# First loads reordered, zero products in TensorE's gaps, 64x64 score tiles, and one place for the softmax, in a fused attention and two-layer kernel on one core

## The chip, the cores and the metric

The kernel runs on one core of a Trainium2 chip. Its five engines (TensorE for matrix products, VectorE or DVE, ScalarE or ACT, GpSimd or POOL, and SyncE or SP, whose queue issues the transfers here) work through their own instruction lists in order and wait for each other by semaphores. The metric is the device time of one execution in microseconds (us), here the median of 3 runs.

## The reference: what is computed

Attention over q, k and v of shape (4 batches, 8 heads, 576 positions, 64) has two parts that are added. The local part lets each position look at the keys less than 4 positions away. The pooled part averages q, k and v over groups of 4 positions (576 become 144), does a full softmax attention on these, and repeats each result 4 times. The sum, as 2304 tokens of 512 features, goes through two layers in turn:

```python
out_d = sm_attn(q_d, k_d, v_d)               # pooled by 4, 144 x 144 scores
out_up = np.repeat(out_d, factor, axis=2)
scores = np.where(abs(i - j) < 4, scale * q @ k.T, -1e9)
x = out_up + softmax(scores) @ v             # 2304 x 512
h = x @ w_in;  x = (h - tanh(h)) @ w_out     # d_ff 2048
h = x @ w2_in; out = (h * cos(h)) @ w2_out
```

## The kernel before, in words

**Units of attention.** The attention is cut into 36 units, 9 in each batch. A local unit (five in a batch) covers 116 queries in two halves of 58, each half against a stretch of 64 keys. A pooled unit (four in a batch) covers 72 of the 144 pooled queries of four heads. Each unit passes through the same steps: `scores` on TensorE; `top_score` and `maximum` on DVE; `exponentials` on ACT (8 instructions for a local unit, 4 for a pooled one, each adding up its row sums); `guard`, `invert` and `normalise` on DVE; `transposes` on TensorE; `evacuate` on ACT (PSUM to SBUF); `mixes` on TensorE (probabilities times v); and `gather` on DVE, which adds the result to the token array `x`. In the trace TensorE shows each float32 product as two records, a transpose and a float32r product as one.

**Local scores.** `scores` first writes the mask into two PSUM banks with two products of the identity `eye_r` and `mask_r`, 256 columns each. Then it adds 8 products of the full array, 128 weights columns by 64 key columns. Their weights `qb` hold two heads in a block-diagonal form whose other half is zeros, so one product gives the scores of both heads. Weights are 512 KB for each local unit, half of them zeros.

**First stage.** Units 0 to 8 (four local, four pooled, one local: the first batch) run in a loop over k = 0 to 10. At step k TensorE does `scores(k)`, then `mixes(k-3)`, then `transposes(k-2)`; DVE does the maximum of unit k, then normalises unit k-1 and gathers unit k-3; ACT evacuates k-2 and exponentiates k. Four pairs of PSUM banks rotate over the units, so `scores(k)` also waits until unit k-4 is gathered. DVE sums k over groups of 4 in `pool_k` (at k = 2, all four pairs) and makes the high halves of the first weights in `hi_piece` (at k = 5 and 6). POOL does the same sums for q and v and then makes the low halves of the weights.

**Main stage.** The weights and activations of the two layers are split in a high and a low float32r part, and each product is done as three (high times high, and the two cross terms). Step s of 96 in each layer is one tile of 384 tokens and one chunk of 128 hidden features: `hidden(s)` is 12 products of 384 columns, `contract(s)` 12 more (9 of 512 columns in the second layer). `hidden` runs two steps ahead of `contract` in the first layer. Between them ACT does tanh (`tanh_of_h`) and the high part (`g_hi`), DVE h - tanh(h) (`g_of_h`) and the low part (`g_lo`). The other 27 units are threaded into the first layer by places, two to a step: a new unit starts every 5 places; its softmax is finished on DVE 2 places later (`TO_NORMALISE`), its transposes stand 3 places later, its mixes and gather 4 places later. Place 2s stands before `hidden(s+2)` and `g_of_h(s+2)`, place 2s+1 after them and before `contract(s)` and `g_lo(s+2)`.

**POOL and SP in the main stage.** POOL sums each later batch's q, k and v in 16 chunks, each through one of two small buffers, and between the chunks of batch 1 it makes the low halves of the remaining weights (`lo_of_act`; the high halves come from ACT). SP issues every transfer in one fixed order, and waits in it for buffers: the loads of q and k for a local unit wait for the scores of the earlier user of the buffer, the load of v for its mixes, and chunks stand behind those waits.

**First loads.** SP's list begins: identity, q and k of unit 0, mask, q and k of unit 1, pooled k (1152 KB), pooled q (1152 KB), v 0, q and k 2, v 1, pooled v (2 x 576 KB, 72 partitions), v 2, the first 1024 KB of w_in, and only then q and k 3, which wait for `scores(1)`.

Of the kernel before, what the change touches and what calls it, by code (L numbers as in the profile page):

```python
# [13 lines left out]
P = 128  # L14
# [23 lines left out]
MASKS = sorted(set(SHIFTS))  # L38
# [64 lines left out]
def build(nc, qx, kx, vx, qf, kf, v4, w_in, w_out, w2_in, w2_out, mask, eye, out):  # L103
    with ExitStack() as ctx:
# [5 lines left out]
        def at(name, offset, shape, dt):  # L110
# [3 lines left out]
        mask_r = ctx.enter_context(nc.sbuf_tensor("mask_r", [P, 3, 2, KW], F32R))  # L114
# [23 lines left out]
                      for name, skip, shape in (("qb", 0, [P, 1024]), ("kb", 4, [P, 512]), ("vb", 6, [P, DM])))  # L138
# [10 lines left out]
        eye_sb = at("eye_sb", 164, [P, P], F32)  # L149
        mask_sb = at("mask_sb", 164.5, [P, 3, 2, KW], F32)  # L150
# [6 lines left out]
        eye_ld, mask_ld, qf_ld, kf_ld = sem("eye_ld"), sem("mask_ld"), sem("qf_ld"), sem("kf_ld")  # L157
# [13 lines left out]
        eye_ready, mask_ready = sem("eye_ready"), sem("mask_ready")  # L171
# [3 lines left out]
        wi_split, wo_split = sem("wi_split"), sem("wo_split")  # L175
# [58 lines left out]
        TO_TRANSPOSE, TO_MIX, TO_NORMALISE = 3, 4, 2  # L234
# [6 lines left out]
        def _(sp):  # L241
# [133 lines left out]
        def _(pe):  # L375
            for s in (scored, transposed, mixed, h_done, o_done):
                pe.sem_inc(s, CREDIT)
            pe.wait_ge(eye_ready, 1)

            def keep_warm(count):  # L380
                for n in range(count):
                    MM(ps[:, 7, 0:P], eye_f, eye_f, start=True, stop=True)

            def scores(u):
# [4 lines left out]
                if kind == "local":  # L389
                    i = LBUF[u]  # L390
                    pe.wait_ge(qk_ld[i], 32 * loads_upto(u))
                    m = MASKS.index(SHIFTS[n])
                    for k in range(2):
                        MM(ps[:, bank + k, 0:256].rearrange("p (a k) -> p a k", a=2), eye_r[:, :],
                           mask_r[:, m, :, :].rearrange("p h k -> p (h k)").unsqueeze(1).broadcast_to([P, 2, 2 * KW]),
                           start=True, stop=False)
                    for pair in range(PAIRS):
# [123 lines left out]
            for k in range(FIRST + 3):  # L521
# [4 lines left out]
                if k < 2:  # L526
                    keep_warm(4)
# [504 lines left out]
```

## Time and profile before

| what | value |
|---|---|
| median of 3 runs | 986.03 us (985.72 to 986.42) |
| the profiled execution | 987.78 us |
| its span, first to last instruction | 985.8 us |
| mean granted TensorE clock | 0.969 |
| TensorE busy | 933.0 us (95%) |
| DVE busy | 554.3 us (56%) |
| ACT busy | 387.3 us (39%) |
| POOL busy | 194.1 us (20%) |

The span is shorter than the execution's own time by 2.0 us, which lie around it. A busy TensorE is an average over stages: the page's 40 slices show it at 4 to 7 tenths in the first three slices and at 7 to 9 (9 is 90% or more) in all others, and the granted clock at half in the second and third slice.

### The profile page before, as it was taken

The numbers are of one execution on the slowest core, as the hardware profiler recorded it, in microseconds if no ns is written. First come the engines' busy times: TensorE is split into PE (matmuls) and PEld (weight loads), VectorE is DVE, ScalarE is ACT, GpSimd is POOL, SyncE is SP. The second block draws the span as 40 slices with busy tenths as digits, with TensorE's granted clock in tenths as the row PEclk, the third lists the DMA queues.
The fourth block names the chain that finished last, engine by engine and source line by source line (L and its number), as shares of the span: only waits on it lengthen the run. The fifth ranks groups of instructions, "written<-read, shape, count | busy, mean of one in ns | idle before, by whom it ended". The sixth has DMA issues, their size and how long they took to land.

```text
span 985.8 us, 15308 instructions
## 1 busy us (share of the span) xinstructions
PE 933.0 (95%) x5928; PEld 866.1 (88%) x5928; DVE 554.3 (56%) x1085; ACT 387.3 (39%) x1059; POOL 194.1 (20%) x228
## 2 busy tenths in 40 slices
PE   4679879998999999999999999999999999999998
PEld 4569769998999988999999999999999999999997
DVE  3463445435444544344323569777777687677775
ACT  3244434333433343433322234344344343443433
POOL 3483680123201232000003994000000000000000
PEclk9559999999999999999999999999999999999999
DMA  9663220142210333002003331100000000000000
GB/s 299 236 232 120 93 71 1 65 158 90 88 68 1 97 118 110 1 32 77 18 15 118 128 127 66 33 33 1 33 33 28 5 33 1 33 1 1 33 1 33
DMA packets 30384, 67.31 MB, mean 68 GB/s; under 512 B 2840, under 2 KB 6168, under 8 KB 29912
## 3 DMA queue, kind: packets, MB, share of 16 engines
q1 hardware_dynamic: 30312, 66.33, 19.5%
q8 instruction: 47, 0.77, 0.3%
q14 instruction: 25, 0.20, 0.1%
HBM read 56.89 MB, written 9.44 MB: 67 GB/s over the span
## 4 chain that ended last, share of the span: by engine, by line
PE 80%; DVE 8%; ACT 5%; DMA 2%; issue 2%; POOL 1%; SPq 0%; DVEq 0%; ACTq 0%
PE ps L473 35%; PE ps L517 20%; PE ps L498 15%; PE ps L400 4%; ACT pr_all L572 3%; DVE pr_all L733 2%; DMA kb<-kx_in 2%; DVE gl L807 1%; DVE fn L799 1%; PE ps L450 1%; DVE stats L708 1%; PE ps L442 1%; PE ps L420 1%; PE ps L411 1%; PE ps L426 1%
## 5 line engine op out<-in xcount | busy, mean ns | idle before, releaser
L473 PE MATMUL ps<-xh,wi_hi 128*128 128x384 f32 x768 | 262.7, 342 | 2.4 <-issue 2.4
L473 PE MATMUL ps<-xh,wi_lo 128*128 128x384 f32 x768 | 258.7, 337 | 0.0
L473 PE MATMUL ps<-xl,wi_hi 128*128 128x384 f32 x768 | 258.2, 336 | 0.0
L473 PEld LDWEIGHTS ps<-xh,wi_hi 128*128 128x128 f32 x768 | 144.7, 188 | 9.3 <-issue 3.9
L473 PEld LDWEIGHTS ps<-xl,wi_hi 128*128 128x128 f32 x768 | 144.8, 189 | 4.0
L473 PEld LDWEIGHTS ps<-xh,wi_lo 128*128 128x128 f32 x768 | 144.6, 188 | 0.0
L799 DVE TENSOR_TENSOR fn<-ps,fn 128x384 f32<-128x384 f32 x96 | 53.4, 556 | 162.1 <-ACT fn L600 161.9
L498 PE MATMUL ps<-gh,wo_hi 128*128 128x384 f32 x384 | 133.6, 348 | 1.6 <-POOL wo_lo L948 1.4
L612 ACT ACTIVATE gh<-rem 128x384 fp32r<-128x384 f32 x96 | 50.5, 526 | 212.9 <-PE ps L517 141.8
L498 PE MATMUL ps<-gl,wo_hi 128*128 128x384 f32 x384 | 129.8, 338 | 0.0
L498 PE MATMUL ps<-gh,wo_lo 128*128 128x384 f32 x384 | 129.7, 338 | 0.0
L517 PE MATMUL ps<-wo_hi,gl 128*128 128x512 f32 x288 | 113.9, 396 | 0.0
L517 PE MATMUL ps<-wo_lo,gh 128*128 128x512 f32 x288 | 113.7, 395 | 0.0
L517 PE MATMUL ps<-wo_hi,gh 128*128 128x512 f32 x288 | 111.9, 389 | 0.0
L600 ACT ACTIVATE fn<-ps 128x384 f32<-128x384 f32 x96 | 47.5, 495 | 163.9 <-PE ps L473 163.9
L807 DVE TENSOR_TENSOR gl<-fn,gh 128x384 fp32r<-128x384 f32 x96 | 66.3, 691 | 72.8 <-ACT gh L612 68.3
L815 DVE TENSOR_SCALAR fn<-ps 128x384 f32<-128x384 f32 x96 | 53.3, 555 | 63.9 <-PE ps L473 63.9
L572 ACT ACTIVATE pr_all<-ps,stats 128x64 f32<-128x64 f32 (+1 forms) x176 | 55.6, 336 | 82.0 <-DVE stats L714 82.0
L922 POOL TENSOR_TENSOR chunk<-chunk 128x288 f32<-128x288 f32 (+1 forms) x48 | 40.8, 851 | 199.2 <-PE ps L411 84.2
L498 PEld LDWEIGHTS ps<-gh,wo_hi 128*128 128x128 f32 x384 | 72.9, 190 | 4.2 <-POOL wo_lo L948 1.7
L498 PEld LDWEIGHTS ps<-gl,wo_hi 128*128 128x128 f32 x384 | 73.1, 190 | 0.0
L498 PEld LDWEIGHTS ps<-gh,wo_lo 128*128 128x128 f32 x384 | 73.1, 190 | 0.0
(87 smaller groups left out, 1258.8 us busy)
## 6 DMA issues: line engine op xcount, KB each, us to landing
qb<-qx_in SPq DMA_DIRECT2D x20, 512.0 KB, 3.6
wi_raw<-w_in_in SPq DMA_DIRECT2D x32, 256.0 KB, 4.1
wo_raw<-w_out_in SPq DMA_DIRECT2D x8, 1024.0 KB, 7.0
kb<-kx_in SPq DMA_DIRECT2D x20, 256.0 KB, 4.0
vb<-vx_in SPq DMA_DIRECT2D x20, 256.0 KB, 2.7
y_between<-stage SPq DMA_DIRECT2D x6, 768.0 KB, 4.6
x<-y_between SPq DMA_DIRECT2D x6, 768.0 KB, 4.8
out<-stage SPq DMA_DIRECT2D x18, 256.0 KB, 2.0
```

The source lines that it names most:

```text
L400: mm = MM(ps[:, bank + slot // 4, slot % 4 * KW:(slot % 4 + 1) * KW], qb[i][:, slot * P:(slot + 1) * P], kb[i][:, slot * KW:(slot + 1) * K ...
L473: mm = MM(ps[:, h_bank(s), 0:NT], w, xx[:, kc, :], start=(n == 0), stop=(n == last))
L498: mm = MM(ps[:, j, 0:NT], w[:, c % 4, cols], gg[:, :], start=(first and n == 0), stop=(last and n == 2))
L517: mm = MM(ps[:, out_bank(t, j), :], gg[:, cols], w[:, c % 4, :], start=(first and n == 0), stop=(last and n == 2))
L572: e = nc.scalar.activation(p_u[0:n, c * w:(c + 1) * w], src, ACT.Exp, scale=scale, bias=negmax[0:n, u % 2, c:c + 1], accum_out=sums[0:n, u ...
L600: nc.scalar.activation(fn[s % 2][:, :], ps[:, h_bank(s), 0:NT], ACT.Tanh).then_inc(f_done, 1)
L612: nc.scalar.activation(gh[s % 3][:, :], g[:, :], ACT.Copy).then_inc(gh_done, 1)
L733: nc.vector.tensor_tensor(p, p, recip[0:n, u % 2, 0:k].unsqueeze(2).broadcast_to([n, k, w]), ALU.mult).then_inc(normed, 1)
L799: nc.vector.tensor_tensor(fn[s % 2][:, :], h, fn[s % 2][:, :], ALU.subtract).then_inc(g_done, 1)
L807: nc.vector.tensor_tensor(gl[s % 3][:, :], g[:, :], gh[s % 3][:, :].bitcast(F32), ALU.subtract).then_inc(gl_done, 1)
L815: nc.vector.tensor_scalar(fn[s % 2][:, :], ps[:, h_bank(s), 0:NT], 1.0 / TWO_PI, MAGIC, ALU.mult, ALU.add).then_inc(u_done, 1)
L922: TT(rows[:, 0:2 * w], rows[:, 0:2 * w], rows[:, 2 * w:4 * w], ALU.add).then_inc(pool_part, 1)
```

## The change

1. SP's first loads are reordered: one constant array (identity and three 64-column masks, 160 KB) in place of two, pooled k and q in two halves each, q and k 3 and v 2 ahead of the second halves, pooled v after them, then v 3, and the first w_in after that.
2. The zeros go: q of a local unit is 256 KB in place of 512 KB.
3. The local scores are 16 products of 64x64 tiles of the array in place of 8 of the full array: head p of a pair takes rows and PSUM partitions 64p to 64p+63. The mask products stay.
4. TensorE gets products of a zero tile `warm` (512 columns, float32r): 7, 3, 10 and 4 of them at k = 0 to 3, one at each k from 4 to 8, and 6 after the loop, in place of 4 small ones at k = 0 and 1. They wait for the same bank as `scores(k)`. In the first stage `transposes(k-2)` now stands ahead of `scores(k)`.
5. In the main stage `guard`, `invert` and `normalise` follow `maximum` at once on DVE, at the unit's own place; DVE waits there for ACT's exponentials.
6. `pool_k` is divided over k = 2 and 4, `hi_piece` moves to k = 7 and 8; the first two low pieces of w_in move from POOL to DVE (k = 9); the high pieces of the first w_out move from POOL to ACT, after the first `split_x`. Pooled units wait only for the half of the sums that they read.

```diff
-MASKS = sorted(set(SHIFTS))
+MASKS = sorted(set(s for pair in SHIFTS for s in pair))
...
-            sp.dma_start(eye_sb[:, :], eye).then_inc(eye_ld, 16)
+            sp.dma_start(const_sb[:, :], const).then_inc(const_ld, 16)
             load_qk(0)
-            sp.dma_start(mask_sb[:, :, :, :], mask).then_inc(mask_ld, 16)
             load_qk(1)
-            sp.dma_start(kf_0[:, :, :], kf[0]).then_inc(kf_ld, 16)
-            sp.dma_start(qf_0[:, :, :], qf[0]).then_inc(qf_ld, 16)
             load_v(0)
             load_qk(2)
+            load_fours(kf, kf_0, kf_ld, 0)
+            load_fours(qf, qf_0, qf_ld, 0)
             load_v(1)
+            load_qk(3)
+            load_v(2)
+            load_fours(kf, kf_0, kf_ld, 1)
+            load_fours(qf, qf_0, qf_ld, 1)
             for c in range(2):
                 sp.dma_start(v4_0[c][0:QH, :, :], v4[0, c]).then_inc(v4_ld[c], 16)
-            load_v(2)
+            load_v(3)
             load_wi(0, 0, w_in)
-            load_qk(3)
+            load_qk(8)
+            load_v(8)
             load_wo(0, 0, w_out)
-            load_qk(8)
-            load_v(3)
-            load_v(8)
...
-            def keep_warm(count):
+            def keep_warm(count, bank):
                 for n in range(count):
-                    MM(ps[:, 7, 0:P], eye_f, eye_f, start=True, stop=True)
+                    MM(ps[:, bank, :], warm[:, 0:P], warm[:, :], start=True, stop=True)
...
-                    for pair in range(PAIRS):
-                        for hf in range(2):
-                            slot = 2 * pair + hf
-                            mm = MM(ps[:, bank + slot // 4, slot % 4 * KW:(slot % 4 + 1) * KW],
-                                    qb[i][:, slot * P:(slot + 1) * P], kb[i][:, slot * KW:(slot + 1) * KW],
+                    for slot in range(2 * PAIRS):
+                        cols = slice(slot * KW, (slot + 1) * KW)
+                        for p in range(2):
+                            rows = slice(p * D, (p + 1) * D)
+                            mm = MM(ps[rows, bank + slot // 4, slot % 4 * KW:(slot % 4 + 1) * KW], qb[i][rows, cols], kb[i][rows, cols],
                                     start=False, stop=(slot % 4 == 3))
...
+            FILL = {0: 7, 1: 3, 2: 10, 3: 4}
             for k in range(FIRST + 3):
+                if k <= FIRST:
+                    pe.wait_ge(gathered, after(bank_user(k) + 1))
+                    keep_warm(FILL.get(k, 1), banks(k))
                 if k == 0:
-                    pe.wait_ge(mask_ready, 1)
+                    pe.wait_ge(const_ready, 2)
+                if 0 <= k - 2 <= FIRST:
+                    transposes(k - 2)
                 if k <= FIRST:
                     scores(k)
-                if k < 2:
-                    keep_warm(4)
                 if 0 <= k - 3 < FIRST:
                     mixes(k - 3)
-                if 0 <= k - 2 <= FIRST:
-                    transposes(k - 2)
+            keep_warm(6, banks(5))
...
-                if k == 2:
-                    for pair in range(PAIRS):
-                        pool_k(pair)
                 if 0 <= k - 3:
                     gather(k - 3)
-                if 5 <= k < 7:
-                    hi_piece(2 * k - 10)
-                    hi_piece(2 * k - 9)
+                if k in (2, 4):
+                    pool_k(k - 2)
+                    pool_k(k - 1)
+                if 7 <= k < 9:
+                    hi_piece(2 * k - 14)
+                    hi_piece(2 * k - 13)
+                if k == 9:
+                    lo_piece(0)
+                    lo_piece(1)
...
             def attention(place):
-                done, now, summed = unit_at(place, TO_MIX), unit_at(place, 0), unit_at(place, TO_NORMALISE)
+                done, now = unit_at(place, TO_MIX), unit_at(place, 0)
                 if done is not None:
                     gather(done)
                 if now is not None:
                     top_score(now)
                     maximum(now)
-                if summed is not None:
-                    guard(summed)
-                    invert(summed)
-                    normalise(summed)
+                    guard(now)
+                    invert(now)
+                    normalise(now)
```

## Rows read from the trace of the kernel before

**Rows 1.** Windows, whole run: busy time of each engine, granted clock, DMA share, GB/s.

```profile
6.50:20.00 13.50, 11.44 (x72) 11.31 (x73) 2.73 (x7) 4.95 (x32) 4.91 (x7) 1.00 1.03 374
20.00:31.20 11.20, 0.66 (x4) 0.26 (x2) 5.60 (x13) 2.96 (x17) 8.71 (x15) 0.50 1.00 310
31.20:70.70 39.50, 31.00 (x309) 25.61 (x309) 23.44 (x49) 17.06 (x76) 23.34 (x25) 0.50 0.66 231
70.70:141.70 71.00, 60.66 (x463) 56.66 (x463) 30.96 (x53) 32.85 (x104) 40.24 (x48) 0.95 0.29 95
141.70:550.00 408.30, 396.82 (x2892) 377.77 (x2893) 174.38 (x341) 149.15 (x491) 66.90 (x86) 1.00 0.20 67
550.00:985.80 435.80, 432.45 (x2194) 394.50 (x2192) 316.54 (x620) 179.04 (x339) 49.83 (x47) 1.00 0.09 33
```

**Rows 2.** Waits of TensorE, 70 to 550 us: total, times, longest.

```profile
PE ps L420 <- DVE pr_all L733: 13.9, 13, 2.9
PE ps L450 <- POOL vd L925: 3.8, 1, 3.8
...
PE ps L426 <- DVE pr_all L733: 2.3, 8, 0.7
PE ps L498 <- POOL wo_lo L948: 1.4, 1, 1.4
```

**Rows 3.** Timeline of TensorE, first stage: start, length, in brackets the idle before.

```profile
31.26 0.77 PE L394 MATMUL ps<-mask_r,eye_r 128*128 128x256 f32 x2 [10.60 <-DMA kb<-kx_in]
...
42.20 1.24 PE L411 MATMUL ps<-kd,qd 64*72 64x144 f32 x8 [1.15 <-DVE x L754]
...
44.42 1.11 PE L420 MATMUL ps<-eye_r,pr 128*128 128x128 f32 x4
45.92 1.24 PE L411 MATMUL ps<-kd,qd 64*72 64x144 f32 x8 [0.39 <-DVE x L754]
```

**Rows 4.** Chain that ended last, first and second stage: start, length, what.

```profile
15.23 15.90 DMA kb<-kx_in
...
70.69 4.19 PE ps L473 x12
...
102.20 2.09 PE ps L473 x12
```

**Rows 5.** The same chain at unit 9, softmax to transposes.

```profile
80.07 0.61 DVE stats L708
...
81.98 1.40 ACT pr_all L572 x9
...
85.86 0.70 DVE pr_all L733
...
86.60 0.66 PE ps L420 x4
```

**Rows 6.** The same chain: groups of small products at the full clock.

```profile
104.29 0.62 PE ps L442 x32
...
107.42 1.74 PE ps L400 x16
...
156.67 0.70 PE ps L450 x16
```

**Rows 7.** Timeline of TensorE: pooled scores and the product after them.

```profile
125.56 0.71 PE L411 MATMUL ps<-kd,qd 64*72 64x144 f32 x8
126.20 0.44 PE L498 MATMUL ps<-gh,wo_hi 128*128 128x384 f32 x1
```

**Rows 8.** Timeline of TensorE: two long waits for the softmax.

```profile
118.40 0.66 PE L420 MATMUL ps<-eye_r,pr_all 128*128 128x128 f32 x4 [2.94 <-DVE pr_all L733]
...
240.05 0.66 PE L420 MATMUL ps<-eye_r,pr_all 128*128 128x128 f32 x4 [2.52 <-DVE pr_all L733]
```

**Rows 9.** Window after the first of these waits, columns as in Rows 1.

```profile
119.00:122.40 3.40, 3.40 (x13) 3.29 (x11) 0.56 (x1) 1.01 (x2) 0.89 (x1) 0.50 0.00 0
```

**Rows 10.** Timeline of POOL: first v chunk of batch 1 behind SP's queue.

```profile
126.81 0.73 POOL L922 TENSOR_TENSOR chunk<-chunk 72x256 f32<-72x256 f32 x1 [6.92 <-DMA chunk<-v_in]
```

More of the change, by code:

```diff
@@ L100, in after, with build @@
     return count + CREDIT
-def build(nc, qx, kx, vx, qf, kf, v4, w_in, w_out, w2_in, w2_out, mask, eye, out):
+def build(nc, qx, kx, vx, qf, kf, v4, w_in, w_out, w2_in, w2_out, const, out):
     with ExitStack() as ctx:
@@ L155, in build @@
         eye_f = eye_r[:, :].bitcast(F32)
-        eye_ld, mask_ld, qf_ld, kf_ld = sem("eye_ld"), sem("mask_ld"), sem("qf_ld"), sem("kf_ld")
+        const_ld = sem("const_ld")
+        qf_ld, kf_ld = ([sem(f"{name}{hs}") for hs in range(2)] for name in ("qf_ld", "kf_ld"))
         v4_ld = [sem(f"v4_ld{c}") for c in range(2)]
@@ L404, in scores @@
                     if b == 0:
-                        pe.wait_ge(pooled, after(4))
-                        pe.wait_ge(pooled_k, after(4))
+                        pe.wait_ge(pooled, after(2 * hs + 2))
+                        pe.wait_ge(pooled_k, after(2 * hs + 2))
                     else:
@@ L445, in mixes @@
                 else:
-                    pe.wait_ge(pooled, after(12 + CHUNKS * b))
+                    pe.wait_ge(pooled, after(12 + CHUNKS * b if b else 8 + 4 * hs))
                     for h4 in range(4):
@@ L787, in hi_piece, with lo_piece @@
                 nc.vector.tensor_copy(wi_hi_of(0, c), wi_raw[:, c, :]).then_inc(hi_dve, 1)
+            def lo_piece(c):
+                ve.wait_ge(hi_dve, after(c + 1))
+                nc.vector.tensor_tensor(wi_lo[:, c, :], wi_raw[:, c, :], wi_hi_of(0, c).bitcast(F32), ALU.subtract).then_inc(lo_dve, 1)
             def split_x(t, kc):
@@ L968, in split_w @@
                     lo_piece(n, c, out_weights)
[L970 removed]
             for pair in range(PAIRS):
+                gp.wait_ge(qf_ld[pair // 2], 16)
                 sum_of_four(qf_0[:, pair, :], SD, qd[:, pair, :])
[L973 to L977 removed]
+            for hs in range(2):
+                for c in range(2):
+                    gp.wait_ge(v4_ld[c], 16)
+                    for cc in (2 * hs, 2 * hs + 1):
+                        sum_of_four(v4_0[c][0:QH, cc, :], P, vd[0:QH, c, cc * P:(cc + 1) * P])
+            for c in range(2, KC):
                 gp.wait_ge(hi_dve, after(c + 1))
                 lo_piece(0, c, False)
[L980 removed]
+            for c in range(KC):
+                lo_of_act(0, c, True)
             split_w(0, 1, False)
@@ L1009 @@
         for hf, (q0, qn, k0) in enumerate(HALVES[n]):
-            for p in range(2):
-                qx[:, n, p, :, :, hf, p, 0:qn] = qp[:, p, :, :, q0:q0 + qn]
+            qx[:, n, :, :, :, hf, 0:qn] = qp[:, :, :, :, q0:q0 + qn]
             kx[:, n, :, :, :, hf, :] = kp[:, :, :, :, k0:k0 + KW]
@@ L1018 @@
     row, col = np.arange(P)[:, None] % KW, np.arange(KW)[None, :]
-    mask = np.stack([np.stack([np.where(np.abs(col - row - s) < FACTOR, 0.0, MASKED / SCALE) for s in m], 1) for m in MASKS], 1)
+    const = np.concatenate([np.eye(P)] + [np.where(np.abs(col - row - s) < FACTOR, 0.0, MASKED / SCALE) for s in MASKS], 1)
     arrays = {
-        "qx": qx.reshape(B, NL, P, 1024), "kx": kx.reshape(B, NL, P, 512), "vx": vx.reshape(B, NL, P, DM),
+        "qx": qx.reshape(B, NL, P, 512), "kx": kx.reshape(B, NL, P, 512), "vx": vx.reshape(B, NL, P, DM),
         "qf": four(qp), "kf": four(kp), "v4": v4,
         "w_in": moe_w_in, "w_out": moe_w_out, "w2_in": moe2_w_in, "w2_out": moe2_w_out,
-        "mask": mask.astype(np.float32), "eye": np.eye(P, dtype=np.float32),
+        "const": const.astype(np.float32),
     }
```

59 lines of the change are left out of this document (30 added, 29 removed).

## The prediction

> **What bounds the kernel now.** I read the windows first. They divide the run in three. From 550 us on TensorE is busy 432.5 of 435.8 us at the full clock, 2.4 GHz [rows 1]; nothing in the change touches that layer. From 70.7 to 550 us TensorE is busy too (60.7 of 71.0, then 396.8 of 408.3 us), so here a microsecond counts if it is a TensorE gap or a TensorE product. Before 70.7 us no layer product has run, and the clock is at its half level, 1.2 GHz, from 20.0 us on. So the first stage is latency, and all of it lies ahead of everything.
>
> In the first stage the timeline shows `scores(3)` starting at 31.26 us after 10.60 us of idling for its keys [rows 3], and the chain carries 15.9 us of that one transfer [rows 4]. From there a step takes the time between two starts of pooled scores, 42.20 to 45.92 us, 3.7 us [rows 3]: scores, maximum, normalise, gather, next scores. The first layer product starts at 70.69 us [rows 4], 39.4 us after `scores(3)`.
>
> In the main stage the waits say what TensorE's gaps are: 13.9 and 2.3 us in 21 waits for `normalise` ahead of transposes, 3.8 us for the pooled v of POOL, 1.4 us for a low weight half [rows 2]. That is 21.4 us of a loss of 22.1 (10.3 + 11.5 in the windows, with small rests).
>
> **Loads, and the start of the first stage.** In bytes, q and k 3 are now complete after 3.87 MB of the list (160 KB, then 512 KB for each of units 0 to 3, 256 KB each for v 0 and v 1, two halves of 576 KB); before, 8.6 MB stood up to there. At the 374 GB/s of the first window [rows 1] that is 3.96e6 bytes in 10.6 us, landing at about 13 to 14 us with the start. It is also held by `scores(1)`, whose buffer it takes; that ends at about 11 us, since the seven first zero products at half clock cost 7 x 512 / 1.2 GHz = 3.0 us from about 2.9 us on and let `scores(0)` begin only near 6. So unit 3 is bound by the steps before it and not by data. Following the queues with durations of rows 5 and 6 (scores 1.5 us at full clock, maximum 0.8, eight exponentials 2.4, normalising 1.1), `scores(1)` ends at 11, `normalise(0)` at 13.2, `scores(2)` at 15.2, and after `normalise(1)` at 17.0, `scores(3)` starts at 17.5 us: 13.8 us earlier. The ten zero products at k = 2 lie in the wait for `normalise(0)`, the four at k = 3 (0.85 us) in that for `normalise(1)`.
>
> Behind it SP now waits at v 3 for `mixes(1)` (about 23 us), with the first w_in behind it. Its 1.3 MB land near 29 us, `hi_piece` wants them at 37 or later, so this wait is covered by 8 us. The pooled v of batch 0 lands by 25 us and is wanted at about 34.
>
> **The rest of the first stage.** I take the old 39.4 us from `scores(3)` to the first layer product and change it. Always: after `scores(8)`, ACT no longer evacuates unit 6 between, because the transposes went ahead of the scores: 2.0 us less. The moves of `hi_piece`, `lo_piece` and `pool_k` stay on DVE between the same steps and cancel but for one low piece pair against POOL's. Transposes now stand in the cycle instead of beside it, and a zero product too, in five steps: at full clock 0.41 + 0.21 us, at half 1.06 (four records of 1.11, overlapping) [rows 3] + 0.43. Then the clock decides:
> - stays full: transposes and fill + 3.1; two local scores go from 4.0 us at half clock to 1.6 each, - 4.8; four pooled ones from 1.2 to 0.65, - 2.2; with - 2.0, 33.5 us, first layer product at 51.
> - is at half for all of it: + 7.5, two local scores - 1 each, - 2.0: 42.9 us, product at 60.5.
>
> Before, the clock fell at 20.0 us after TensorE had idled 2 us and then done small products, and it did not rise in the next 50 us although TensorE was "busy" 31.0 of 39.5 us [rows 1]. The new steps have a gap of about 1.8 us each and one zero product. Against it, a wait of 2.52 us at 240 us let nothing fall, one of 2.94 us did at 119 [rows 8, 9]. I expect the clock to fall on the way, after the dense k = 2 and 3: product at **57 us**, 13.7 earlier. The six zero products then run ahead of the layer, so its first twelve products, 4.19 us at half against 2.09 at full [rows 4], give back another 1.5.
>
> **Softmax in one place.** At unit 9 the chain goes top score, exponentials, tanh, high and low part, and only then `normalise` at 85.86, transposes at 86.60 [rows 5]. From the end of `scores` TensorE has three groups of twelve, 3 x 2.09 = 6.3 us [rows 4], before the transposes want it. The new order takes 0.7 + 0.15 + 2.4 + 1.1 = 4.4 us for a local unit, less for a pooled one. So the waits for `normalise` go. I keep 1.7 us of the 16.2 (0.7 lies under POOL's path below, 1.0 for stretched DVE instructions where POOL works): **14.5 us**. The wait of 2.94 us goes with the clock that fell after it, 3.4 us at half [rows 9], **1.8 us** of full-clock work. What is queued behind DVE's new wait for the exponentials is `g_of_h` or `g_lo`. But ACT does tanh and the high part after the same exponentials, so DVE loses only the 1.1 us of normalising; `g_lo` is ready 5.0 us after the scores, `contract(s+2)` wants it 8.8 us after them (four groups and the transposes). Covered by 3.8 us.
>
> **64x64 scores.** The trace has no such pair of diagonal tiles. Before, 16 records take 1.74 us, 109 ns each. Now there are 32. With four tiles in turn (`mixes`) 32 records take 0.62 us; with two column tiles 16 take 0.70, 44 ns each [rows 6]; with two row tiles and 144 columns 8 take 0.64, 80 ns each [rows 7]. The diagonal pair is nearest to two tiles with 64 columns: 32 x 42 ns = 1.35 us, 0.4 saved. Bounds 0.62 (1.1 saved) and 32 x 109 ns = 3.5 us (1.75 lost). 15 local units in the main stage: **6.0 us** saved, bounds + 16.8 and - 26. The halved q has no further price there; these loads are not waited for.
>
> The Trainium skill, TensorEngine Tiling (Array Packing), section Restrictions and Gotchas, speaks against this part: different row tiles cannot access the same PSUM bank at the same time, and here both write one bank. Rows show row tiles side by side only where they wrote different banks (`mixes` and pooled scores both do). By that rule the second tile would wait; this is the rival "tiles in turn" below.
>
> **POOL.** Between `mixes(11)` and `mixes(12)` SP's last six chunks of batch 1 wait for `mixes(11)`, and POOL, idle 6.92 us for them [rows 10], needs about 15 us. TensorE waits 3.8 and 1.4 us in it [rows 2]. That stretch stays as it is whenever TensorE comes to it; POOL reaches it with time to spare. No gain is counted. ACT's four copies for w_out (2.2 us) come ahead of the first tanh and end about when `hidden(0)` does; POOL's low halves are done 5.5 us after that product's start, `contract(0)` comes after 8.6.
>
> **The sum.** 13.7 + 1.5 + 14.5 + 1.8 + 6.0 = 37.5 us. From the span of 985.8 that leaves 948.3; the profiled execution has 2.0 around it, and the median of 986.03 stands 1.75 below that execution, so from the median: **948.5 us**.
>
> **Rivals.**
> 1. The clock stays full through the first stage. For it: the 2.52 us wait without a fall; against it: 31 of 39.5 us busy that did not lift it. Product at 51: **942.5 us**.
> 2. Tiles in turn: each of the 32 records at the dearest small-tile row, 80 ns, 2.56 us in place of 1.35. 15 x 1.2 = 18 in the main stage, about 2 in the first: **968.5 us**. For it: no row with two row tiles in one bank. Against it: the other small tiles all overlap, and these write different partitions.
> 3. The main stage keeps half of its waits for `normalise`, because DVE's small instructions are stretched beside POOL or the wait appears at `g_of_h`: 7.3 + 0.9 less: **956.7 us**. That is the change not doing what part 5 says.
> 4. A load in the reordered list comes late (v 3 holding w_in, or pooled v) and the first layer product starts near 65: **956.5 us**.
> 5. Slower: DVE, held at the exponentials, gives `g_lo` late at each unit and TensorE waits in `contract(s+2)`. It must be late by the 3.8 us of cover and then by 37.5 / 27 = 1.4 us more at each of 27 units before the whole is slower, 5.2 us later than reckoned; at 5.5 us, **989 us or above**. Nothing in the rows does this.
>
> **Chances.** Forecast 0.45, rival 1 0.27, rival 2 0.09, rivals 3 and 4 0.08 each, rival 5 0.03. The likeliest case is 948.5 with 943 to 954 of its own. The range takes the clock's other case with a cheaper tile (942.5 less 6) and rivals 3 and 4, and leaves out rivals 2 and 5: 936 to 962. Faster, by over 0.2% (about what a measurement of this kernel tells from no change), 0.96; within 0.2% 0.01; slower 0.03.
>
> **What would show it.** `scores(3)` near 17.5 us; the first layer product between 51 and 60, with the clock of 22 to 50 us telling which; no waits of transposes for `normalise` above a few tenths; a local unit's scores at 1.3 us plus the mask; the 3.8 us wait for pooled v still there. The prediction is wrong if small tiles take 2.5 us or more, if the loads set the first stage, or if `g_lo` shows up as what `contract` waits for.

## The result, and the profile after

The changed kernel takes 945.91 us, the median of four runs (944.53 to 950.68), beside 986.22 us before (four runs, 985.72 to 987.13). The ratio is 0.960, 95% interval 0.9565 to 0.9633. The profiled execution has a span of 942.4 us, 43.4 less than the 985.8 before, at a mean granted clock of 0.982 (before 0.969). The medians differ by less, 40.3 us: the profile before is an execution 1.6 us above its median, the profile after one 1.4 us below its own.

The page of the changed kernel: TensorE in 40 slices, and its granted clock in tenths.

```profile
PE   7689989999999999999999999999999999999998
...
PEclk9579999999999999999999999999999999999999
```

Of the granted clock only the second and third slices are still far from full. The windows of the changed kernel, cut at the first layer product (57.70 us) and at the point from which no attention unit is left (506.6), answer to [rows 1]:

```profile
24.00:28.00 4.00, 2.06 (x33) 1.63 (x37) 3.90 (x9) 2.15 (x9) 3.77 (x7) 0.93 0.69 191
28.00:31.20 3.20, 0.65 (x25) 0.47 (x17) 3.03 (x7) 1.55 (x8) 3.04 (x5) 0.50 0.88 280
31.20:57.70 26.50, 20.75 (x191) 16.57 (x192) 15.97 (x35) 11.19 (x43) 6.96 (x11) 0.50 0.95 339
57.70:128.00 70.30, 64.09 (x567) 59.80 (x566) 32.27 (x55) 34.10 (x107) 61.01 (x64) 0.97 0.30 89
128.00:506.60 378.60, 378.36 (x3030) 362.36 (x3029) 162.32 (x338) 149.40 (x491) 58.93 (x80) 1.00 0.20 64
506.60:942.40 435.80, 432.52 (x2194) 394.57 (x2192) 316.59 (x620) 179.03 (x339) 50.31 (x49) 1.00 0.10 33
```

The last window is the second layer, and it has the length of before, 435.8 us. The one ahead of it has lost its gaps: TensorE is busy 378.36 of 378.60 us, where 11.5 us were free before [rows 1]. The rest of the gain stands ahead of 57.7 us. The timeline of TensorE there, in the changed kernel (start, length; in brackets the idle before and what ended it), answers to [rows 3]:

```profile
3.15 3.35 PE L388 MATMUL ps<-warm 128*128 128x512 f32 x7 [3.15 <-DVE warm L716]
...
6.87 1.16 PE L411 MATMUL ps<-kb,qb 64*64 64x64 f32 x32
...
17.40 0.48 PE L405 MATMUL ps<-mask_r,eye_r 128*128 128x256 f32 x2
...
21.34 0.51 PE L388 MATMUL ps<-warm 128*128 128x512 f32 x1 [1.92 <-DVE x L770]
...
44.61 1.97 PE L411 MATMUL ps<-kb,qb 64*64 64x64 f32 x32
...
52.74 1.11 PE L430 MATMUL ps<-eye_r,pr_all 128*128 128x128 f32 x4 [1.91 <-DVE pr_all L749]
53.79 1.28 PE L460 MATMUL ps<-pt,vd 72*64 72x72 f32 x16
55.00 2.93 PE L388 MATMUL ps<-warm 128*128 128x512 f32 x6
57.73 0.52 PE L485 MATMUL ps<-xh,wi_hi 128*128 128x384 f32 x1
```

`scores(3)` starts at 17.40 us with no wait for its keys; before it stood at 31.26 behind 10.60 us of idling [rows 3]. The first layer product starts at 57.73 in place of 70.69 [rows 4]: 12.96 us. Each of the five steps that start between 21 and 43 us still begins with an idle of 1.4 to 2.6 us for a gather (L770, the last L788), and the clock is at its half level, 1.2 GHz, from shortly before 28 us on: the same 32 records take 1.16 us at 6.87 and 1.97 at 44.61.

From the first layer product to the end the span goes from 915.1 to 884.7 us: 30.4 us. The waits of TensorE in the changed kernel, 40 to 550 us (total, times, longest), answer to [rows 2]:

```profile
PE ps L430 <- DVE pr_all L749: 2.9, 2, 1.9
PE ps L460 <- POOL vd L947: 2.4, 1, 2.4
PE ps L510 <- POOL wo_lo L970: 2.0, 1, 2.0
...
PE ps L452 <- ACT pr_all L599: 0.9, 1, 0.9
PE ps L436 <- DVE pr L749: 0.7, 1, 0.7
```

Of the two waits of L430 for `normalise` the longer, 1.91 us, is the one at 52.74 in the first stage, and so is the 0.7 of L436; in the main stage 0.97 us is left of 16.2.

That column understates what a wait costs. Layer products start every 0.17 us and are recorded 0.33 us long, so the idle before the next row counts from a recorded end that lies 0.16 us too late. Timeline of TensorE in the kernel before, at unit 9:

```profile
85.74 0.34 PE L473 MATMUL ps<-xh,wi_lo 128*128 128x384 f32 x1
86.60 0.66 PE L420 MATMUL ps<-eye_r,pr_all 128*128 128x128 f32 x4 [0.53 <-DVE pr_all L733]
```

From start to start 0.86 us pass, 0.69 more than the usual 0.17, where the column says 0.53. Summed in this way over the 27 transposes of the main stage, the waits are 20.3 us before and 1.7 us after, 18.7 less.

The chain that ended last, in the changed kernel at units 9 and 10 and at `mixes(12)` (start, length), answers to [rows 5 to 7]:

```profile
70.29 1.46 DVE pr_all L749
71.79 0.66 PE ps L430 x4
77.68 1.08 PE ps L411 x32
...
120.35 0.46 POOL vd L947
120.94 0.74 PE ps L460 x16
```

The 32 records of the local scores take 1.08 us in place of 1.74 [rows 6]. What a unit gains in time is 0.53 us and not that difference, as the starts of the rows around show. Timeline of TensorE, before and then in the changed kernel:

```profile
77.64 0.40 PE L394 MATMUL ps<-mask_r,eye_r 128*128 128x256 f32 x2
...
79.58 0.42 PE L473 MATMUL ps<-xh,wi_hi 128*128 128x384 f32 x1
```

```profile
77.28 0.40 PE L405 MATMUL ps<-mask_r,eye_r 128*128 128x256 f32 x2
...
78.69 0.44 PE L510 MATMUL ps<-gh,wo_hi 128*128 128x384 f32 x1
```

From the first mask product to the next layer product 1.94 us passed and now 1.41, at each of the 15 local units of the main stage: 8.0 us in sum. (A part of the 0.66 goes to the mask products, which lie 0.33 us ahead of the first score product in place of 0.24.)

Unit 9's `normalise` is over at 71.8 us, as the last thing ahead of its transposes; that is the one place where it still holds them. The stretch from `mixes(11)` to `mixes(12)`, bound by POOL's pooled v, lasts from 101.98 to 120.94 us, 18.96 us; before it lasted from 122.7 to 141.69, 18.99.

### The profile page after: what moved, and what is told of

Same layout as the page of the kernel before. It is cut to its first block, busy times and chain, and to the rows that moved or that the text cites. A ratio compares the mean times of both kernels' runs of the same rounds, so it can differ in the third digit from the quotient of the medians.

```text
span 942.4 us, 15991 instructions
## 1 busy us (share of the span) xinstructions
PE 915.7 (97%) x6267; PEld 849.1 (90%) x6267; DVE 544.4 (58%) x1088; ACT 390.1 (41%) x1063; POOL 188.9 (20%) x222
## 4 chain that ended last, share of the span: by engine, by line
PE 92%; DVE 3%; ACT 2%; POOL 2%; issue 1%; DMA 0%; DVEq 0%; SPq 0%; ACTq 0%
PE ps L485 41%; PE ps L529 21%; PE ps L510 21%; PE ps L411 2%; PE ps L421 1%; PE ps L452 1%; PE ps L460 1%; PE ps L430 1%; PE ps L388 1%; ACT pr_all L589 1%; PE ps L436 1%; DVE stats L724 1%; PE ps L405 1%; POOL chunk L944 0%; POOL vd L947 0%
## 5 line engine op out<-in xcount | busy, mean ns | idle before, releaser
L827 DVE TENSOR_TENSOR gl<-fn,gh 128x384 fp32r<-128x384 f32 x96 | 62.8, 654 | 41.7 <-ACT gh L629 41.4
L629 ACT ACTIVATE gh<-fn 128x384 fp32r<-128x384 f32 x96 | 50.7, 528 | 59.1 <-DVE fn L819 58.5
```

The source lines that it names most:

```text
L629: nc.scalar.activation(gh[s % 3][:, :], g[:, :], ACT.Copy).then_inc(gh_done, 1)
L827: nc.vector.tensor_tensor(gl[s % 3][:, :], g[:, :], gh[s % 3][:, :].bitcast(F32), ALU.subtract).then_inc(gl_done, 1)
```

## The experiments

Each kernel is the changed one with the edit shown. They ran in three groups (the changed kernel again and 1 to 3; 4 to 7; 8 to 11), each beside runs of the kernel before on the same chip (medians 987.19, 986.23 and 984.97 us). The changed kernel itself was run again in the first group. "First product" is the start of the first layer product in the profiled execution, "rest" the span from there on; two profiles of the changed kernel differ by 0.4 us in the one and 2.3 in the other, so a difference between two profiles of less than some 2 us says nothing.

| kernel | median us | ratio to before, 95% interval | span | first product | rest |
|---|---|---|---|---|---|
| changed kernel | 945.91 | 0.9599, 0.9565 to 0.9633 | 942.4 | 57.73 | 884.7 |
| changed kernel, again | 946.33 | 0.9592, 0.9568 to 0.9615 | 944.3 | 57.33 | 887.0 |
| 1 normalise two places late | 965.35 | 0.9784, 0.9747 to 0.9821 | 964.4 | 59.05 | 905.3 |
| 2 scores on the full array | 963.21 | 0.9755, 0.9722 to 0.9787 | 963.2 | 67.88 | 895.3 |
| 3 one tile, then the other | 966.21 | 0.9788, 0.9753 to 0.9823 | 961.1 | 61.50 | 899.6 |
| 4 no zero products | 947.56 | 0.9613, 0.9587 to 0.9639 | 944.7 | 56.77 | 887.9 |
| 5 loads in the old order | 958.33 | 0.9716, 0.9687 to 0.9745 | 956.7 | 69.39 | 887.3 |
| 6 transposes ahead of the fill | 948.60 | 0.9632, 0.9603 to 0.9661 | 944.5 | 58.06 | 886.4 |
| 7 fill ahead of the mixes too | 942.65 | 0.9567, 0.9540 to 0.9594 | 942.7 | 56.16 | 886.5 |
| 8 transposes ahead from k = 4 | 943.96 | 0.9600, 0.9571 to 0.9630 | 939.6 | 54.39 | 885.2 |
| 9 edits 7 and 8 together | 941.80 | 0.9568, 0.9543 to 0.9593 | 938.3 | 53.09 | 885.2 |
| 10 and fill in the last gap | 941.54 | 0.9564, 0.9535 to 0.9594 | 939.7 | 54.59 | 885.1 |
| 11 zeros in the loads again | 946.44 | 0.9621, 0.9596 to 0.9646 | 946.1 | 58.88 | 887.2 |

**The changed kernel again.** No edit; it is what the others of its group are held against.

> The changed kernel again, as the reference of this group: 944.5 to 948 us, scores(3) at 17.4 us, first layer product at 57.7 us, 15 groups of local scores in the main stage at 1.08 us each.

It gave 946.33 us, ratio 0.9592.

**1. Normalise two places late.** It undoes the softmax in one place, in the main stage alone.

```diff
-                    guard(now)
-                    invert(now)
-                    normalise(now)
+                if summed is not None:
+                    guard(summed)
+                    invert(summed)
+                    normalise(summed)
```

> The changed kernel with guard, invert and normalise again two places later. Theory: part 5 alone took TensorE's waits for normalise away; they come back at 14 to 16 us in sum, with one stretch of half clock (1.8), so the run is 14 to 18 us longer than the changed kernel, about 962. Rival: the shorter scores and the earlier first stage had removed them anyway, or DVE's waiting now costs elsewhere what it saves; then it is within 3 us of the changed kernel.

19.0 us more than the changed kernel beside it; 18.3 of the 20.1 us that the spans differ by lie behind the first product. Its waits of TensorE, 40 to 550 us, bring back the rows of before:

```profile
PE ps L430 <- DVE pr_all L749: 15.2, 14, 2.6
PE ps L436 <- DVE pr_all L749: 2.3, 8, 0.7
```

The same waits were 13.9 us in 13 and 2.3 in 8 before [rows 2]. So the place of `normalise` on DVE was what made them. Counted from start to start over the 27 transposes of the main stage they are 19.7 us here, beside 1.4 in the changed kernel of the same group: 18.3 more, as much as the loss behind the first product. (The 1.7 us ahead of it are no effect of the edit, since up to there the instructions are the same: 1.1 of them are there already at the end of `scores(0)`; the last section has the row.)

**2. Scores on the full array.** The eight products a unit of before, with q padded by zeros again, so loads and product go back together.

```diff
-                        for p in range(2):
-                            rows = slice(p * D, (p + 1) * D)
-                            mm = MM(ps[rows, bank + slot // 4, ...], qb[i][rows, cols], kb[i][rows, cols],
+                        mm = MM(ps[:, bank + slot // 4, ...], qb[i][:, slot * P:(slot + 1) * P], kb[i][:, cols],
```

> The changed kernel with the local scores as 8 products of the full array again, q with its zeros (512 KB). Theory: 15 times 0.66 us (1.74 against 1.08) in the main stage and about 1.5 us in the first, 10 to 12 us longer, about 957. Rival: the shorter scores only make TensorE wait elsewhere (normalise, evacuation), then under 5 us. The zeros in the loads are expected to cost under 1 us of it.

16.9 us more by the medians; in the profiles 10.5 stand before the first layer product and 8.3 behind it. Behind it 15 local units pay 1.94 us in place of 1.40 from the mask to the next layer product, 8.0 us. The first stage cost more than the 1.5 us expected, and its timeline of TensorE shows where:

```profile
6.81 0.77 PE L405 MATMUL ps<-mask_r,eye_r 128*128 128x256 f32 x2 [0.31 <-DMA kb<-kx_in]
7.38 3.51 PE L409 MATMUL ps<-kb,qb 128*128 128x64 f32 x16
...
12.50 3.51 PE L409 MATMUL ps<-kb,qb 128*128 128x64 f32 x16
15.77 3.86 PE L388 MATMUL ps<-warm 128*128 128x512 f32 x10
...
20.14 1.90 PE L409 MATMUL ps<-kb,qb 128*128 128x64 f32 x16
...
24.27 0.48 PE L405 MATMUL ps<-mask_r,eye_r 128*128 128x256 f32 x2
```

The first two units' products run at 219 ns a record (3.51 / 16), the third's at 119. Each of the first two costs 2.35 us more than the 1.16 of the changed kernel, and the ten zero products 3.86 in place of 2.56; `scores(3)` comes at 24.27 in place of 17.40 us. `scores(8)`, once more, takes 3.51 in place of 1.97. Whether it is the products or the zeros in the loads was open, and experiment 11 answers it.

**11. Zeros in the loads again.** The small tiles stay; q is loaded with 512 KB, and the second half of it, zeros, is read by nobody.

```diff
-        "qx": qx.reshape(B, NL, P, 512), ...
+        "qx": np.concatenate([qx.reshape(B, NL, P, 512), np.zeros((B, NL, P, 512), np.float32)], 3), ...
```

> The changed kernel, small tiles and all, but each local unit's q is loaded with 256 KB of zeros again, which nothing reads. It parts the 17 us of a2 in products and loads. Theory: the loads cost little, under 2 us (q and k 3 are held by scores(1), not by bytes), and a2's 10.5 us in the first stage are the products of the full array at half clock. Rival: the 1.3 MB more are what was late, and the first layer product starts 3 us or more after 57.7 us.

First product at 58.88 us in place of 57.3 to 57.7, and a ratio of 0.9621, whose interval overlaps those of the changed kernel. The zeros that the loads lost are worth 0 to 2 us. So most of experiment 2's 10.5 us in the first stage is full-array products, 219 ns a record where they take 109 to 119 at the full clock.

**3. One tile, then the other.** The same 16 products; the first tile's eight come first, then the second tile's.

```diff
-                    for slot in range(2 * PAIRS):
-                        for p in range(2):
+                    for p in range(2):
+                        for slot in range(2 * PAIRS):
```

> The changed kernel with the same 16 products of 64x64 tiles, but the eight of one diagonal tile first and then the eight of the other, in place of turn by turn. Theory: 34 ns a record is two tiles overlapping although they write one bank, and that needs the turn; then a record is 60 to 68 ns, a group about 2.0 us, 13 to 16 us longer. Rival: a product on a 64x64 tile is cheap by itself and nothing overlaps; then 34 ns a record stays and the time does not move by over 1 us.

19.9 us more by the medians, 16.8 by the spans, where 13 to 16 were expected; of the 16.8, 4.2 lie ahead of the first layer product and 12.6 behind it (15 units, 2.15 us in place of 1.40 from the mask to the next layer product, are 11.3). The chain of experiment 3, the row that was 1.08 us for the same 32 records:

```profile
67.47 1.83 PE ps L411 x32
```

57 ns a record (1.83 / 32) when a tile follows itself, 34 when the tiles take turns. The start times of single records in the two traces say what that is. Tile by tile a record starts every 58 ns. In turn each tile still starts one every 58 ns, and the other tile's record starts 6 to 7 ns after it. So it is the products that lie side by side, and not only one tile's weights loading beside the other's product, though both write the same PSUM bank.

**4. No zero products.** Neither those of the steps nor the six at the end.

```diff
-            FILL = {0: 7, 1: 3, 2: 10, 3: 4}
+            FILL = {k: 0 for k in range(FIRST + 1)}
...
-            keep_warm(6, banks(5))
```

> The changed kernel without any zero product (none at k = 0 to 8, none after the loop). Theory: the clock is at its half level for the whole first stage; scores(2) and scores(3) end 1.7 and 3.4 us later, steps 4 and 5 lose 1.4 us each, the first twelve layer products take 4.2 in place of 2.4 us, and about 2.5 us come back because no zero product stands in the way: 3 to 7 us longer than the changed kernel. Rival: the fill only moves work about and the time is the same within 1.5 us, or shorter by the 1.3 us that the six last ones hold up the first layer product.

947.56 us, ratio 0.9613, 1.2 to 1.7 us above the changed kernel by the medians, which the intervals don't separate: 3 to 7 us were expected, and the rival came true. The timeline of TensorE and the windows say why:

```profile
54.06 1.28 PE L460 MATMUL ps<-pt,vd 72*64 72x72 f32 x16
56.77 0.66 PE L485 MATMUL ps<-xh,wi_hi 128*128 128x384 f32 x1 [1.43 <-DVE x L789]
```

```profile
10.00:20.00 10.00, 5.12 (x48) 4.54 (x50) 4.85 (x14) 7.25 (x46) 2.86 (x4) 0.61 0.95 316
...
28.00:56.70 28.70, 18.98 (x226) 15.28 (x226) 19.67 (x44) 12.36 (x52) 8.62 (x12) 0.52 1.00 361
```

The clock is lower early (0.61 from 10 to 20 us, 1.00 with the fill), and in the late part about the same. But the last pooled mixes stand at 54.06 us beside 53.79: the steps go at the pace of DVE and ACT. And without the six zero products at the end the layer begins 2.71 us after the start of these mixes, in place of 3.94, at 56.77 us, if at half clock: its first twelve products take 3.76 us in place of 2.37.

**5. Loads in the old order**, with constants and q as changed.

```diff
+            for hs in range(2): load_fours(kf, kf_0, kf_ld, hs)
+            for hs in range(2): load_fours(qf, qf_0, qf_ld, hs)
             load_v(0)
             load_qk(2)
...
-            load_qk(3)
-            load_v(2)
...
-            load_v(3)
+            load_v(2)
             load_wi(0, 0, w_in)
+            load_qk(3)
+            load_wo(0, 0, w_out)
```

> The changed kernel with the first loads in the order of before (both halves of pooled k and q ahead of v 0, first w_in ahead of q and k 3), still without zeros. Theory: q and k 3 stand behind 7.1 MB and land at 26 to 28 us, scores(3) starts 9 to 10 us later than 17.4, and the first layer product 7 to 10 us later than 57.7, the run as much longer. Rival: most of the first stage's gain is from the zeros taken out and the steps' order; then under 4 us.

958.33 us, 12 more than the changed kernel. Its timeline of TensorE at `scores(3)`:

```profile
28.78 0.77 PE L405 MATMUL ps<-mask_r,eye_r 128*128 128x256 f32 x2 [8.61 <-DMA kb<-kx_in]
```

The wait for unit 3's keys is back. `scores(3)` is 11.4 to 12.0 us late and the first layer product 11.7 to 12.1 (7 to 10 were expected): from `scores(3)` on the first stage takes 40.6 us here and 40.3 in the changed kernel.

**6. Transposes ahead of the fill.** Each step of the chain then ends without a zero product in it.

```diff
             for k in range(FIRST + 3):
+                if 0 <= k - 2 <= FIRST:
+                    transposes(k - 2)
                 if k <= FIRST:
                     pe.wait_ge(gathered, after(bank_user(k) + 1))
                     keep_warm(FILL.get(k, 1), banks(k))
...
-                if 0 <= k - 2 <= FIRST:
-                    transposes(k - 2)
```

> The changed kernel with transposes(k-2) ahead of the wait for the bank of scores(k) and of the zero products. Theory: the transposes lie in the cycle from gather to gather, 0.5 us at full and 1.1 us at half clock; ahead of the wait they run while DVE still gathers (0.63 us), so 0.4 to 0.6 us come back at each of k = 4 to 8: 2 to 3 us shorter, first layer product at 55 us. Rival: TensorE gets to them no earlier because normalise and the last gather come together; no change.

No gain, where 2 to 3 us were expected: 0.9632, first product at 58.06. The timeline of TensorE of experiment 6 shows what took its place:

```profile
13.29 0.65 PE L430 MATMUL ps<-eye_r,pr 128*128 128x128 f32 x4 [2.93 <-DVE pr L749]
13.70 4.12 PE L388 MATMUL ps<-warm 128*128 128x512 f32 x10
17.65 0.40 PE L405 MATMUL ps<-mask_r,eye_r 128*128 128x256 f32 x2
```

The ten zero products, which the changed kernel runs at 10.16 us in the wait for `normalise(0)`, now stand behind it, and `scores(2)` comes at 17.65 us in place of 13.59. `scores(3)` comes 5 us late, at 22.38, and the first layer product only 0.3 to 0.7: what the early units lost, the later ones made good.

**8. Transposes ahead from k = 4.** As experiment 6, but the steps k = 2 and 3 stay as changed.

```diff
+                if k >= 4 and k - 2 <= FIRST:
+                    transposes(k - 2)
...
-                if 0 <= k - 2 <= FIRST:
+                if 2 <= k < 4:
                     transposes(k - 2)
```

> The changed kernel with transposes(k-2) ahead of the wait for the bank only from k = 4 on; k = 2 and 3 keep their ten and four zero products in front. Theory: b2 lost 4 to 5 us at k = 2 and 3, where the zero products then stood behind the wait for normalise (scores(2) at 17.7 in place of 13.6 us), and gained them back at k = 4 to 8 (3.6 to 4.6 us a step in place of 4.1 to 6.0). So this one starts the first layer product 3 to 4 us before the changed kernel, at 53 to 54.5 us, and takes about 943. Rival: b2's short steps came from a clock that stayed full longer and not from the order; then about 946.

First product at 54.39 us, 2.9 to 3.3 earlier, with the rest unchanged; by the medians 943.96 and a ratio of 0.9600, in which no gain shows. The profiled execution, 941.49, is the fastest of its five.

**7. Fill ahead of the mixes too.** Five more zero products a step, in the wait for the evacuated probabilities.

```diff
                 if 0 <= k - 3 < FIRST:
+                    if k <= FIRST:
+                        pe.wait_ge(evacuated, after(k - 3 + 1))
+                        keep_warm(5, banks(k - 3))
                     mixes(k - 3)
```

> The changed kernel with five more zero products ahead of mixes(k-3) at each of k = 3 to 8, in the bank of unit k-3, after its evacuation; they lie in the 1.9 to 2.5 us in which TensorE waits for DVE. Theory: the clock fell at about 27.7 us for want of work, and with them it stays full to the end of the first stage: first layer product 4 to 6 us earlier, at 52 to 54 us. Rival: it falls all the same, and at half clock five of them take 2.1 us and hold up mixes and gather: 2 to 5 us longer.

The windows of experiment 7, which in the changed kernel read 0.81, 0.50 and 0.50 for the clock:

```profile
20.00:32.00 12.00, 8.81 (x138) 6.11 (x137) 9.69 (x22) 6.76 (x34) 10.03 (x15) 1.00 0.62 172
32.00:40.00 8.00, 7.24 (x74) 5.28 (x75) 3.12 (x7) 2.84 (x10) 2.97 (x6) 0.79 1.03 384
40.00:50.00 10.00, 7.19 (x108) 5.54 (x106) 7.59 (x20) 5.18 (x26) 2.02 (x2) 0.98 1.06 388
```

The clock is now full for most of the first stage, and the first layer product starts at 56.16, only 1.2 to 1.6 us earlier, where 4 to 6 were expected. DVE's and TensorE's timelines say where the faster clock went:

```profile
48.16 1.22 DVE L740 TENSOR_SCALAR stats<-stats 128x8 f32<-128x8 f32 x1
...
49.65 1.47 DVE L752 TENSOR_TENSOR pr_all<-pr_all,stats 128x512 f32<-128x512 f32 x1
```

```profile
51.18 1.11 PE L430 MATMUL ps<-eye_r,pr_all 128*128 128x128 f32 x4 [3.14 <-DVE pr_all L752]
```

TensorE waits 3.14 us for unit 8's softmax (1.91 and 2.90 in the two profiles of the changed kernel), with guard and normalise at 1.22 and 1.47 us beside a low piece on POOL (0.87 and 1.47 in the changed kernel); in that wait the clock falls again (the four transposes take 1.11 us), and the six zero products at the end take 2.93 us, as in the changed kernel.

**9. Edits 7 and 8 together.** The diff is the sum of the two.

> c1 with the five zero products of b3 ahead of mixes(k-3). Theory: the clock stays full to scores(8), steps of 3.6 us, first layer product 1 to 2 us before c1, 52 to 53 us, about 941 to 942. Rival: DVE's chain of a step (maximum, normalise, gather, 3.2 us and more beside POOL) is the whole step at either clock, and the product starts as in c1.

First product at 53.09 us, mean clock 0.993, median 941.80, ratio 0.9568.

**10. And fill in the last gap.**

```diff
+                if k == FIRST + 2:
+                    pe.wait_ge(gathered, after(6))
+                    keep_warm(8, banks(5))
...
-            keep_warm(6, banks(5))
+            keep_warm(2, banks(5))
```

> c2 with eight zero products in TensorE's last wait (for normalise(8)) and two in place of six after the loop. Theory: in b3 the first low half of x was ready at 54.8 us, but the six last zero products ran at half clock to 56.2; with the clock held in the gap and four fewer in the way the first layer product starts 1.3 us before c2, and its group takes 2.1 us. Rival: those six were no cost, since the other halves of x or the split of w_in come later anyway; same as c2.

941.54 us, ratio 0.9564, the same as experiment 9. The clock is now 0.995 on the mean. The layer begins 2.53 us after the start of the last pooled mixes in place of 3.94, the gain that was looked for; but these mixes stand 2.9 us later than in experiment 9, 1.3 of them already at `scores(3)` (18.21 for 16.91 us), and nothing comes of it.

Experiments 9 and 10 are the fastest versions. Against the changed kernel's 0.9592 and 0.9599 they are 0.2 to 0.4% lower, and the intervals overlap: 9 and 10 clearly beat the kernel before, and beat the change by about as much as these runs can tell from nothing. Part 6 of the change, and the new place of the transposes in the first stage, were not undone alone.

## Why the prediction was right, step by step

The predicted 948.5 us stands 2.6 above the measured 945.91, within its likeliest case (943 to 954). The terms, forecast beside what the two profiles show:

| term | forecast | found | from |
|---|---|---|---|
| first layer product earlier | 13.7 | 12.96 | timeline, 57.73 for 70.69 |
| first twelve products at full clock | 1.5 | 1.8 | 2.37 us for 4.12, from start to start |
| waits for `normalise` | 14.5 | 18.7 | 1.7 us left of 20.3, from start to start |
| half clock after the 2.94 us wait | 1.8 | 1.7 | gone |
| small score tiles, 15 units | 6.0 | 8.0 | 15 x (1.94 - 1.41) |
| POOL's waits | 0 | 0.8 | 4.4 us for 5.2 |
| a wait of mixes for ACT | 0 | -0.9 | new |
| sum | 37.5 | 43.1 | of 43.4 |

The profiles' sum is 5.6 us above the forecast, since two terms were set too low, by 4.2 and 2.0 us. That the medians came out only 2.6 us from it is in part luck, since they differ by 40.3 and not by 43.4. A second stretch at half clock, 3.3 us long behind POOL's wait before and 3.5 us long within POOL's stretch after (112.7 to 116.2 us, granted clock 0.51), is in both profiles and drops out of the table.

Three figures of the prediction are off without changing it: the losses in its two windows add up to 21.8 us and not 22.1, the row it used for the small tiles gives 44 ns and not 42, and by its own working a `g_lo` 5.5 us late gives about 994 us and not 989.

**Loads and the start.** `scores(3)` was forecast at 17.5 us and came at 17.40; the wait for its keys went. Experiment 5 puts the old order back alone, and its first layer product stands at 69.39 us, 1.3 ahead of the kernel before. But experiment 2, which has the new order and the fill and only the full-array scores of before, stands at 67.88, 2.8 ahead. So neither gets the 13 us alone, and both together do: with the old order the keys are late, with the new one and full-array products the first two units are. The forecast put all 13.7 us under the loads; it reckoned scores of 1.5 us at full clock for units 0 and 1, and would have been 7 us out without the tiles, whose full-array forerunners take 3.51 there. The timeline of TensorE in the kernel before has that row already, in the window whose clock reads 1.00 [rows 1]:

```profile
7.13 3.51 PE L400 MATMUL ps<-kb,qb 128*128 128x64 f32 x16
```

So the tiles, forecast at 6.0 us, cost 16.9 by the medians when they are taken out: in the profiles of experiment 2 8.3 in the main stage, and 10.5 here, of which the zeros in the loads are 0 to 2. No load came late behind the reordered ones: rival 4 is out.

**The clock in the first stage.** It was forecast to fall on the way, after the dense steps at k = 2 and 3, and fell shortly before 28 us, after steps that began with idle stretches of 1.9 and 2.4 us. The forecast of 57 us met 57.73. But its picture, in which the clock decides between 51 and 60.5, is off: experiment 7 has the clock full for most of it and gains 1.2 to 1.6 us, and experiment 4 takes out all the fill and loses nothing that can be told. Where the first rival put the price of the clock at up to 9.5 us, the runs show that TensorE's faster products are followed by longer waits for DVE and ACT. So rival 1 did not come true, and where it was brought about, its price was not there.

**Six zero products "run ahead of the layer".** Against the kernel before, the first twelve products take 1.8 us less; against experiment 4, 1.4. And the six hold the layer up: from the start of the last pooled mixes it comes after 3.94 us with them and 2.71 without. So 1.2 us of the term are spent again. The forecast counted only the one side.

**Softmax in one place.** Forecast 14.5 and found 18.7. The step was right and its size too low, because it was taken from the idle column, 16.2 us where 20.3 passed from start to start. Experiment 1 undoes it alone, brings 18.3 us of waits back and loses 18 to 19 us in all. The kept 1.0 us for stretched DVE instructions was the right thing in the right place: of the main stage one wait of 0.97 us is left, at 71.79, behind a `normalise` of 1.46 us. Rival 3 is out, and so is rival 5: no wait for `g_lo` is in the list.

**Small tiles, the other term that was set too low.** The estimate took 42 ns a record from two column tiles; the diagonal pair takes 34 (1.08 / 32), and a unit saves 0.53 us and not 0.4, 15 units 8.0 and not 6.0. Against this part stood a rule of the Trainium skill, TensorEngine Tiling (Array Packing), section Restrictions and Gotchas, that different row tiles cannot access one PSUM bank at the same time. Here they did, in different partitions of it: by experiment 3 one tile alone takes 57 ns a record and two in turn 34, with their records starting 6 to 7 ns apart. Rival 2 is out.

**POOL.** Forecast unchanged, 18.99 us before and 18.96 after. Right. TensorE's two waits in that stretch are 4.4 us in this profile and 5.7 in the second one of the changed kernel, so the 0.8 in the table is no gain to count on.

**A wait that nobody forecast.** Some of ACT's copies for the high weights now stand between a unit's transposes and their evacuation: at 85.88 us four of them take 1.91 us, the evacuation follows at 87.96, and the timeline of TensorE in the changed kernel shows the mixes behind it:

```profile
88.59 0.69 PE L452 MATMUL ps<-pr_all,vb 64*64 64x58 f32 x32 [0.86 <-ACT pr_all L599]
```

That is the -0.9 in the table.

## What to carry to other kernels

When everything waits for one early transfer, order the list of loads by need and count the bytes up to the wanted one, but reckon too what the steps ahead of it cost at the clock that they will have: here the order with the fill was worth 2.8 us, and with cheaper products in the first two steps 13. Softmax parts that are spread over several places on an in-order engine cost a wait at each unit, even where the engine is half idle: put them where the result is made, and check only what gets queued behind. Before filling TensorE's gaps to hold its clock, ask whether its products or another engine's chain sets the step; here more fill brought the full clock and hardly any time. And sum waits and savings from start to start of the rows: recorded ends overlap, and here sums of idle columns and recorded durations would be 3.5 us too low in one term and 1.9 too high in another.

## What the runs showed of the hardware

- Two diagonal 64x64 tiles that write one PSUM bank overlap if they are issued in turn: 34 ns a record, 57 in blocks, at the full clock, with the two tiles' records starting 6 to 7 ns apart.
- After a start of seven zero products of 512 columns from 3.15 us, the same 32 records of `scores(0)` took 1.16 us in the changed kernel and, in a kernel with the same instructions up to there, 1.96 us. The timeline of TensorE in experiment 1:

```profile
6.87 1.96 PE L411 MATMUL ps<-kb,qb 64*64 64x64 f32 x32
```

  The column of the granted clock reads 1.00 in both stretches. It reads 1.00 over the slow products of experiment 2 too, from 6.5 to 16 us. So early in a run it does not tell the speed; the duration of a known product does.
- In experiment 2 TensorE went from the seven zero products, 3.15 to 6.50 us, with 0.31 us of idling into full-array float32 products, and these stayed at 219 ns a record until the ten zero products at 15.77 had run; behind them a record took 119 ns. In the kernel before, with no zero products, `scores(0)` took 219 ns a record and `scores(1)` 134. What in the mix of products made the difference was not taken apart.
- Small DVE instructions were longer while POOL worked on a weight piece: the guard of 128x8 0.87 or 1.22 us in place of 0.16 to 0.18, `normalise` of 128x512 1.47 us in place of 0.69. That POOL is the cause was not tested alone.
